# Gate logits of a finished block: products on GpSimd with sums on ScalarE in place of transposes and products on PE

## The edit

For blocks 0 to 5, `turn_x2` on PE and the copies of its results on ScalarE go. In their place GpSimd multiplies, at steps 3 to 14, two rows-by-column products per step: the 128x320 tile of `x2` times one column of `w_gate`, spread over all partitions (24 products per block: 3 tiles times 8 experts). ScalarE sums each of them along its row in the step after, by an activation with an accumulated output, before that step's relu. Four buffers lie between the two. The columns of `w_gate` are turned once by a DMA through DRAM and spread to the 128 partitions by another (1.3 MB) into space of `raw`, which the experts' weights need later. The loop over the batches is written out, so that all indices and semaphore counts are constants.

```diff
-    TURN_AT = 3
-    LOGITS_AT = TURN_AT + 9
-    CHOOSE_AT = LOGITS_AT + 3
+    TERMS_AT = 3
+    CHOOSE_AT = TERMS_AT + TB * E // 2
...
+    TERMS = 4
...
+    (gate_cols, terms), end = at(raw_at + 4 * RING_AT * PC, ("gate_cols", (P, E, DM), F32), ("terms", (P, TERMS, DM), F32))
...
             half((0, 0), None)
             half((0, TB), 0)
-            with eng.Fori(0, B - 1) as b:
-                half((b + 1, 0), b * 2 + 1)
-                half((b + 1, TB), b * 2 + 2)
+            for b in range(1, B):
+                half((b, 0), b * 2 - 1)
+                half((b, TB), b * 2)
             half(None, BLOCKS - 1)
...
+            sp.dma_start(gate_rows_e, w_gate.rearrange("k e -> e k"), allow_slow_non_contiguous=True).then_inc(gate_turned, 16)
+            load_tile(1, 0)
+            sp.wait_ge(gate_turned, 16)
+            sp.wait_ge(lo_split, NFP)
+            sp.dma_start(gate_cols[:, :, :].rearrange("p e k -> p (e k)"), gate_rows_e.rearrange("e k -> (e k)").partition_broadcast(P)).then_inc(gate_cols_in, 16)
-            for n in range(NC, 2 * NC - 1):
+            for n in range(NC + 1, 2 * NC - 1):
                 load_tile(n // NC, n % NC)
-            with sp.Fori(0, B - 2) as b:
+            for b in range(B - 2):
...
             sp.wait_ge(ordered, 1)
+            sp.wait_ge(logit_done, TB * E * (BLOCKS - 2))
             expert = expert_labelled(sp, 0)
...
@@ GpSimd, at each step after glo and scatter
+                        if later and tiles is not None and TERMS_AT <= step < CHOOSE_AT:
+                            make_terms(m, step, block_par(tiles))
...
+            def make_terms(m, step, par):
+
+                if m == 1 and step == TERMS_AT:
+                    pool.wait_ge(gate_cols_in, 16)
+                for k in range((step - TERMS_AT) * 2, (step - TERMS_AT) * 2 + 2):
+                    n = (m - 1) * TB * E + k
+                    j, e = k // E, k % E
+                    pool.wait_ge(x2_copied, (m - 1) * TB + j + 1)
+                    need(pool, logit_done, n + 1 - TERMS)
+                    pool.tensor_tensor(terms[:, n % TERMS, :], x2[:, par, j, 0:DM], gate_cols[:, e, :], ALU.mult).then_inc(term_ready, 1)
...
@@ ScalarE
-            def take_turned(m, step):
-
-                k = step - TURN_AT
-                act.wait_ge(h_ready, m * NF + step + 1)
-                if step < LOGITS_AT:
-                    act.copy(x2T[:, k // 3, k % 3, :], bank_h[step % 2][:, BT:BT + P]).then_inc(turn_copied, 1)
-                else:
-                    j = step - LOGITS_AT
-                    act.wait_ge(hot_ready, m)
-                    act.copy(logit_sums[:, j, :], bank_h[step % 2][:, BT:BT + E]).then_inc(logits_copied, 1)
+            def sum_terms(m, step):
+
+                act.wait_ge(hot_ready, m)
+                for k in range((step - TERMS_AT) * 2, (step - TERMS_AT) * 2 + 2):
+                    n = (m - 1) * TB * E + k
+                    j, e = k // E, k % E
+                    act.wait_ge(term_ready, n + 1)
+                    act.activation(terms[:, n % TERMS, :], terms[:, n % TERMS, :], ACT.Copy, accum_out=logit_sums[:, j, e:e + 1]).then_inc(logit_done, 1)
...
                         ghi(m, step - 1)
-                        if prev and tiles is not None and TURN_AT <= step < CHOOSE_AT:
-                            take_turned(m, step)
+                        if prev and tiles is not None and TERMS_AT < step <= CHOOSE_AT:
+                            sum_terms(m, step - 1)
...
@@ VectorE
                     if prev and tiles is not None and step == CHOOSE_AT:
-                        dve.wait_ge(logits_copied, (m - 1) * TB + TB)
+                        dve.wait_ge(logit_done, m * TB * E)
                         top_of(m - 1)
...
@@ PE
-                if not (static(m) and m in (0, BLOCKS - 1)) and TURN_AT <= f < CHOOSE_AT:
-                    ins = turn_x2(m, f, m_par)
...
-            def turn_x2(m, f, m_par):
-
-
-                spare = bank_h[f % 2][:, BT:BT + P]
-                if f < LOGITS_AT:
-                    j, n = (f - TURN_AT) // 3, (f - TURN_AT) % 3
-                    pe.wait_ge(x2_copied, (m - 1) * TB + j + 1)
-                    return pe.transpose(spare, x2[:, m_par, j, n * P if n < 2 else DM - P:n * P + P if n < 2 else DM], ident[:, :])
-                j = f - LOGITS_AT
-                pe.wait_ge(wg_in, 32)
-                pe.wait_ge(turn_copied, (m - 1) * 9 + 3 * j + 3)
-                for n in range(3):
-                    ins = pe.matmul(spare[:, 0:E], x2T[:, j, n, :], wg[:, n, :], start=(n == 0), stop=(n == 2))
-                return ins
```

More of the change, by code:

```diff
@@ L129, in build @@
     assert end <= raw_at + 4 * RING_AT * PC
+    (gate_cols, terms), end = at(raw_at + 4 * RING_AT * PC, ("gate_cols", (P, E, DM), F32), ("terms", (P, TERMS, DM), F32))
+    assert end <= top[0]
     acts_at = top[0]
@@ L254, in alone @@
         def alone(b, c):
-            return static(b) and c == 1
+            return b == 0 and c == 1
         def mix_banks(b, c):
@@ L261, in bank_user @@
         def bank_user(b, c):
-            return max(nth(b, c) - 2, -1) + 1 if static(b) and c < TB else nth(b, c)
+            return max(nth(b, c) - 2, -1) + 1 if b == 0 and c < TB else nth(b, c)
         def run_blocks(eng, half):
@@ L303, in ffn_pieces_at @@
                 return [FIRST_AT.index(step)]
-            if static(m) and m == 0 and step in BLOCK0_AT:
+            if m == 0 and step in BLOCK0_AT:
                 return [FIRST_PIECES + BLOCK0_AT.index(step)]
@@ L380, in load_tile @@
                     rows = src.rearrange("b h (c p) d -> b c p h d", p=P)
-                    piece = rows[b, c] if static(b) else rows[bass.ds(b, 1), c].rearrange("b p h d -> p (b h) d")
-                    sp.dma_start(dst, piece).then_inc(tile_in[par], 16)
-                if not (static(n) and n < 2):
+                    sp.dma_start(dst, rows[b, c]).then_inc(tile_in[par], 16)
+                if not (n < 2):
                     load_forget(b, c)
@@ L552, in half @@
                             pool.wait_ge(tile_in[par], b * (64 * NC // 2) + 64 * (c // 2 + 1))
-                            if static(n) and n == 0:
+                            if n == 0:
                                 pool.wait_ge(gate_act, 3)
@@ L568, in half @@
                     if m is not None:
-                        later = not (static(m) and m == 0)
+                        later = not (m == 0)
                         if step == SCATTER_AT and later:
@@ L667, in ghi @@
             def ghi(m, f):
-                if static(m) and m * NF + f < 0:
+                if m * NF + f < 0:
                     return
@@ L718, in half @@
             def half(tiles, m):
-                prev = m is not None and not (static(m) and m == 0)
+                prev = m is not None and not (m == 0)
                 for step in range(NF):
@@ L744, in half @@
                             split_xhi(b, c)
-                        if d == 0 and not (static(n) and n == 0):
+                        if d == 0 and not (n == 0):
                             start_tile(b, c)
@@ L830, in square @@
                 dve.wait_ge(relu_ready, m * NF + f + 1)
-                if static(m) and m == BLOCKS - 1 and f >= 1:
+                if m == BLOCKS - 1 and f >= 1:
                     dve.wait_ge(last_glo, f)
@@ L1267, in mix @@
                 before = bank_user(b, c)
-                if static(n) and n == 0 and d == 2:
+                if n == 0 and d == 2:
                     pe.wait_ge(gate_act, 5)
-                if static(b) and c < TB and d in (2, 3):
+                if b == 0 and c < TB and d in (2, 3):
                     keep_busy(bank_o[1], 5)
@@ L1275, in mix @@
                     need(pe, probs_ready, before * 2)
-                    need(pe, state_updated, ndstate(b, before if static(b) and c < TB else c) * 2)
+                    need(pe, state_updated, ndstate(b, before if b == 0 and c < TB else c) * 2)
                     need(pe, y_summed, before)
@@ L1320, in mix, with first_product @@
                     ins.then_inc(xT_ready, 1)
[L1322 removed]
+            def first_product(m, f, blk):
                 if f == 0:
                     pe.wait_ge(x_split, m * TB + TB)
[L1325 removed]
+                if m == 0:
                     pe.wait_ge(lo_split, win_pieces(f))
@@ L1331, in first_product @@
                             lambda j: win_lo[:, j, cols], False)
-                if not (static(m) and m in (0, BLOCKS - 1)) and TURN_AT <= f < CHOOSE_AT:
-                    ins = turn_x2(m, f, m_par)
-                if not (static(m) and m == 0) and f == RANKS_AT:
+                if not (m == 0) and f == RANKS_AT:
                     pe.wait_ge(consts2, 2)
@@ L1395, in second_product @@
                     pe.wait_ge(glo_ready, m * NF + f + 1)
-                if static(m) and m == 0:
+                if m == 0:
                     pe.wait_ge(lo_split, wout_pieces(f))
@@ L1415, in half @@
```

(2 more changed lines are left out.)

27 lines of the change are left out of this document (13 added, 14 removed).

## What the kernel has to compute

```python
# 1. recurrence over the sequence: B, H, S, D = 4, 8, 768, 40, computed in the kernel by chunks of 128 steps
C = f * C + i * outer(v, k);  n = f * n + i * k
y = sigmoid(o_gate) * (C @ q) / max(|n . q|, 1)
# 2. dense layer: x (3072, 320), w_in (320, 2048), w_out (2048, 320)
x = relu(x @ w_in) ** 2 @ w_out
# 3. one of 8 experts for each token: w_gate (320, 8), w1 (8, 320, 1024), w2 (8, 1024, 320)
logits = x @ w_gate                      # (3072, 8)
e = argmax(logits);  p = softmax(logits)[e]
out = p * (relu(x @ w1[e]) @ w2[e])
```

## Where the time went without the edit

| what | value |
|---|---|
| time, median of 3 runs | 825.23 us (824.93 to 827.45) |
| the profiled execution's own time | 821.93 us |
| its span | 820.1 us |
| PE busy | 778.8 us (95%) |
| GpSimd (POOL) busy | 360.5 us (44%) |
| ScalarE (ACT) busy | 264.9 us (32%) |
| VectorE (DVE) busy | 524.7 us (64%) |

### Profiler output for the unedited kernel

The page is one execution under the profiler, slowest core; times in us unless marked ns, Lnnn a source line. Parts: engine busy times, 40 slices in busy tenths (PEclk is TensorE's granted clock), DMA queues, the critical chain, the costliest instruction groups (busy, mean ns, idle before and its releaser), DMA issues.

```text
span 820.1 us, 17374 instructions
## 1 busy us (share of the span) xinstructions
PE 778.8 (95%) x5334; PEld 740.7 (90%) x5335; DVE 524.7 (64%) x1076; ACT 264.9 (32%) x594; POOL 360.5 (44%) x330
## 2 busy tenths in 40 slices
PE   7869899999999999999999999998999999999994
PEld 7869899999998999999999999998889898999983
DVE  5556775556565557555656556576876778677772
ACT  3134335335335335335433433444000112021330
POOL 4327755324533433532533433246310354348792
PEclk9779999999999999999999999999999999999998
DMA  9876933333332432332433400535321071515640
GB/s 170 165 172 131 206 73 59 59 58 60 88 59 39 95 56 41 81 60 44 88 59 59 87 1 1 180 108 156 117 66 28 19 217 54 164 24 191 189 149 24
DMA packets 154390, 75.76 MB, mean 92 GB/s; under 512 B 108015, under 2 KB 148463, under 8 KB 154320
## 3 DMA queue, kind: packets, MB, share of 16 engines
q1 hardware_dynamic: 142128, 48.86, 29.4%
q10 hardware_dynamic: 9120, 17.30, 7.0%
q0 software_dynamic: 3072, 8.68, 2.9%
HBM read 62.89 MB, written 13.18 MB: 93 GB/s over the span
## 4 chain that ended last, share of the span: by engine, by line
PE 79%; DVE 8%; issue 5%; ACT 3%; POOL 2%; DMA 1%; POOLq 0%; DVEq 0%; ACTq 0%; SPq 0%
PE bank_h L1238 19%; PE bank_o L1405 17%; PE bank_o L1485 10%; PE bank_h L1460 7%; PE bank_b L1300 5%; PE bank_h L1464 4%; PE bank_c L1305 2%; PE bank_c L1292 2%; PE bank_a L1311 2%; PE bank_h L1384 1%; PE bank_a L1474 1%; PE bank_b L1474 1%; PE bank_a L1280 1%; POOL expert_w L543 1%; PE bank_c L1319 1%
## 5 line engine op out<-in xcount | busy, mean ns | idle before, releaser
L596 POOL TENSOR_TENSOR g_lo<-g,g_hi 128x384 fp32r<-128x384 f32 x111 | 120.5, 1086 | 221.7 <-ACT g_hi L673 220.2
L543 POOL TENSOR_TENSOR expert_w<-raw,expert_w 128x1024 fp32r<-128x1024 f32 (+2 forms) x48 | 105.2, 2218 | 110.8 <-ACT expert_w L644 110.5
L673 ACT CAST g_hi<-g 128x384 fp32r<-128x384 f32 x128 | 66.0, 516 | 235.7 <-DVE g L836 232.0
L1405 PE MATMUL bank_o<-wout_hi,g_hi 128*128 128x320 f32 x384 | 128.1, 334 | 5.3 <-POOL g_lo L596 3.0
L1405 PE MATMUL bank_o<-wout_hi,g_lo 128*128 128x320 f32 x384 | 118.6, 309 | 0.0
L1405 PE MATMUL bank_o<-wout_lo,g_hi 128*128 128x320 f32 x384 | 118.4, 308 | 0.0
L1485 PE MATMUL bank_o<-expert_w,hT_hi 128*128 (+1 forms) x448 | 101.4, 314 | 4.6 <-DVE hT_lo L1170 2.9
L644 ACT CAST expert_w<-raw 128x1024 fp32r<-128x1024 f32 (+2 forms) x48 | 44.0, 979 | 186.4 <-PE bank_h L1464 126.5
L836 DVE TENSOR_TENSOR g<-relu 128x384 f32<-128x384 f32 x128 | 77.3, 604 | 18.2 <-ACT relu L733 11.2
L1405 PEld LDWEIGHTS bank_o<-wout_hi,g_hi 128*128 128x128 f32 x384 | 72.3, 188 | 9.6 <-POOL g_lo L596 3.6
L1485 PEld LDWEIGHTS bank_o<-expert_w,hT_hi 128*128 128x128 f32 x448 | 74.0, 188 | 5.7 <-issue 5.7
(11 more groups left out here) (269 smaller groups left out, 1636.7 us busy)
## 6 DMA issues: line engine op xcount, KB each, us to landing
forget_bc<-forget_rows SPq DMA_DIRECT2D x48, 256.0 KB, 4.4
raw<-in_moe_w_dram ACTq DMA_DIRECT2D x12, 512.0 KB, 4.0
raw<-in_moe_w_dram ACTq DMA_DIRECT2D x12, 480.0 KB, 6.0
ex_x<-regions SPq DMA_DIRECT2D x28, 192.0 KB, 2.3
q_in<-in_q_dram SPq DMA_DIRECT2D x24, 160.0 KB, 3.3
k_in<-in_k_dram SPq DMA_DIRECT2D x24, 160.0 KB, 3.9
v_in<-in_v_dram SPq DMA_DIRECT2D x24, 160.0 KB, 4.3
o_in<-in_o_gate_dram SPq DMA_DIRECT2D x24, 160.0 KB, 4.3
```

Of the source, the lines that this page charges most:

```text
L543: pool.tensor_tensor(lo, raw[0:rows, slot, 0:cols], hi[0:rows].bitcast(F32), ALU.subtract).then_inc(lo_split, 1)
L596: pool.tensor_tensor(g_lo[:, r, :], g[:, s, :], g_hi[:, r, :].bitcast(F32), ALU.subtract).then_inc(glo_ready, 1)
L673: act.copy(g_hi[:, r, :], g[:, s, :]).then_inc(ghi_ready, 1)
L1405: ins = pe.matmul(bank_o[j][:, 0:DM], part[:, r, t], w[:, f, :], start=(f == 0 and n == 0), stop=(f == NF - 1 and n == 2))
```

## On the chip

The kernel now needs 0.73% more time.

| | median us | range us | runs |
|---|---|---|---|
| before | 823.8 | 821.15 to 827.45 | 8 |
| after | 830.21 | 827.01 to 833.55 | 8 |

The ratio of after to before is 1.0073, with a 95% interval of 1.0047 to 1.0098: the change made the kernel slower by about 6 us. The profiled execution took 833.55 us, its span 831.4 us. It is the slowest of the eight, and its span is 11.3 us longer than that of the profile before, where the medians differ by 6.4 us: the profiles show where the time went, but make the loss look larger than the timed runs do. The prediction had been 813 us, faster.

A forecast was written before the change was run, and what follows sets the result against it. The prediction took PE to set the main loop's pace, with other engines waiting for it. It summed 825 - 19.5 (work leaving PE) + 8 (leaking delays) to 813 us, range 801 to 829 us.

The forecast's parts named there:

- the leak: Main loop: delay from new GpSimd and ScalarE work that the two-step lag does not absorb; 1 to 1.5 us per block, 8 us.
- PE sets the pace: Main loop: PE busy 79.70 and 80.38 of 81 us; removing 54 transposes and 108 product records wins about 19.5 us.
- Writing the loop out is nothing: Loop over the batches: writing it out in full was taken to cost or win nothing.
- Sizes of the new work: Each block: GpSimd products about 0.9 us, ScalarE sums at least 0.45 us; GpSimd about 71% busy, ScalarE nearly 60%.
- this lag: Main loop: two-step lag absorbs most delay from overfull steps; 1 to 1.5 us per block leaks through, 8 us in all.
- The average load decides: Main loop: neither engine is full on average; a scatter step of 5.9 us against about 4 us is mostly absorbed.
- The turned gate columns arrive while earlier work runs: Turning of the gate columns: they arrive during earlier work; no cost was charged.
- The strongest way to end slower: Sums and products before relu and low part hold PE 0.4 us at 72 steps: 29 us lost, about 834 us; slower 0.21.

## Afterwards

### Why the prediction was wrong

The prediction was 813 us: 19.5 us won on PE, less 8 us for what leaks through from the new work on GpSimd and ScalarE, and nothing for the DMA that turns the gate columns. Measured: 830.21 against 823.8 us, ratio 1.0073. Two steps failed. The main one is the leak: with the transposes gone and neither products nor sums in their place a block took 61.17 us, with both of them 64.81 us. That is 3.6 us per block, about 22 us over six blocks where 8 had been charged, and more than the 18.4 us that PE had won, so that no gain was left. The other is the DMA of 10 KB that turns the columns, which was never priced: put into the kernel before with its result unused, it cost 8.3 us. It made a loss of what would have been near a draw; with the columns turned by PE instead, the time was 1.0028 of the kernel before.

- *PE sets the pace, and what leaves it is worth its distance in the queue: 19.5 us for six blocks, 3.25 each.* Right. With the transposes and logit products gone and nothing in their place, a block took 61.17 us, against 64.23 us with them and the loop written out: 3.06 us.
- *Writing the loop out is nothing.* Right for the time: alone it made 0.9984 of the kernel before (0.9955 to 1.0013). In the profile it shortened a block by 0.8 us (65.04 to 64.23), which the timed runs neither confirm nor rule out; without it the steady blocks of the kernel after would look worse against the kernel before, and not equal.
- *Sizes of the new work: 0.9 us per product, at least 0.45 us per sum, GpSimd at 71%, ScalarE at nearly 60%.* Right: 0.96 and 0.47 us in the profile, 73% and 71% in two stretches, 55% and 56%. The mean of 0.96 us hides two sizes, 0.74 to 0.92 us for a product with nothing of VectorE beside it and 1.06 to 1.80 us beside a square alone or a scan.
- *The second product is two steps behind the first, and this lag absorbs most; 1 to 1.5 us per block leak through, 8 us in all.* This is the term that failed in the steady part, at 3.6 us per block. It is not ScalarE's own work: 23 of the 24 sums, with no products, left the block at 61.17 us. The products without sums made it 63.99. Memsets that keep GpSimd nearly as busy but read nothing made it 62.94, so about 1.8 us come with the full queue (low parts late behind scatters and products) and about 1.0 us with a cost that the prediction did not have at all: VectorE and GpSimd block each other. The split is rough, as with memsets 11 squares were still blocked by low parts, at 1.22 us each. A square of VectorE that overlapped a product took 1.01 us instead of 0.54, and `probs`, which VectorE makes for PE, came late behind such squares. Together products and sums cost another 0.8 us, of which up to half is a stretch of lower clock in one block. PE's weight loads show both parts in the kernel after: in 4.6 blocks they waited 6.2 us for the low part, 5.8 us for `probs` and 3.5 us for the tile that VectorE writes, 3.4 us per block, and for none of these in the kernel before.
- *The average load decides, since single overfull steps are absorbed.* Wrong in the step of the three scatters (the indirect DMAs by which GpSimd sends the rows of a block to their experts), named in the prediction at 5.9 us and judged harmless. With the columns turned by PE, the even deal of two products per step took 826.37 us; dealing the same 24 products out by the room in each step, none beside the scatters, took 819.55, and keeping them out of the step after as well 815.86 us, 1.07% faster than the kernel before.
- *The turned gate columns arrive while earlier work runs.* Wrong, and it was never priced. The DMA that turns `w_gate` moves 2560 single elements, and the loads of the next tile stood behind it for about 30 us; the load of q landed 28.7 us after its issue. PE ran dry for 4.0 us and then worked at spacings of 0.27 instead of 0.15 us until the granted clock was full again. That DMA alone, put into the kernel before with its result unused, cost 8.3 us (ratio 1.0101). In the kernel after, turning the columns by three PE transposes instead brought the first two blocks in 8.8 us earlier in the profile, 5.2 us of it in block 1, but only about 3.7 us by the timed ratios, 1.0073 to 1.0028. How much of the whole loss it made is known only between these. The Trainium skill, page "DMA: Bandwidth & Descriptors", section "Specifications", asks for transfers of at least 512 bytes for full rate; these were of 4 bytes, and the trace agrees, with 1, 5, 9, 17 and 28 GB/s moved in the five stretches of 4 us from 103 to 123 us, while the DMA engines were busy for 0.55 to 1.12 of the time.
- *The strongest way to end slower: sums and products, in line before relu and low part, hold PE by 0.4 us at each of 72 steps.* The direction was right, the mechanism half: the low part was held by the products, but putting the relu ahead of the sums changed nothing (64.67 us per block). Nor was the loss even: PE's weight loads waited for a low part 6 times in 4.6 blocks, and moving products away from the step of the scatters, where the distance of relus had risen from 3.8 to 6.3 us, and then from the step after, won 6.8 and 3.7 us. That the time came near the 834 us of this rival is luck, as it came from fewer, longer waits and the DMA.

In figures: the prediction had -19.5 + 8 = -11.5 us. With 6 x 3.06 = 18.4 us won, 6 x 3.6 = 22 us leaked and 3.7 to 8.8 us for the turning DMA, the sum is +7 to +12 us; the profiled executions differ by 11.3 us in span, the timed medians by 6.4 us.

Open: what exactly the rest is with the products dealt out best (63.36 us against 61.17). VectorE's lateness can make such a loss (doubled squares on VectorE alone took a block from 61.17 to 63.48 us), but a smaller delay spread evenly (4.5 us per block) cost only 0.35 us, and no run took the conflict away while the products stayed. A part of such differences may be the clock: the profiles show one stretch of about 4 us at a mean granted clock of 0.57 in blocks 2 to 5 of the kernel after (296 to 300 us) and of the best deal (243 to 247 us), and none in the kernel before and in the one with neither; no run priced them. A spread of 1.3 MB to all partitions remains in every version that makes products; its own price was not measured.

### What to carry to other kernels

Work moved off a full engine is worth its distance there (3.06 us per block here, as predicted), but the engine that takes it has to be read step by step: an in-order queue that is 71% full on average and overfull beside three scatters gave all of it back, and dealing the same work out by the room in each step, with the columns turned by PE, made a gain of 1.07% from a loss of 0.73%. Before giving GpSimd operations that read SBUF, look at what VectorE does at the same time with two SBUF inputs, since an engine that got no work can become the late one. A one-time DMA of single elements was priced here by its count of elements and by the loads that queued behind it, not by its bytes.

### What the runs showed of the hardware

- A DMA of 2560 elements of 4 bytes kept the loads behind it waiting for about 30 us; one issue of a 160 KB load behind it took 12.66 us in one kernel and 25.39 us in another, instead of 0.4 us.
- A VectorE product of 128x384 took 0.54 us alone and 1.01 us on average beside a GpSimd product; on one partition instead of 128 the GpSimd product took the same 0.86 us and slowed it as much (1.07 us). Under GpSimd memsets 21 of 23 took 0.53 to 0.56 us; the other two, which began in the last 0.03 us of a GpSimd operation that reads, took 0.95 and 1.84 us. A GpSimd product beside one of VectorE's scans took 1.66 to 1.80 us, with nothing of VectorE beside it 0.74 to 0.92.
- GpSimd took 1.11 us for a product of 320 elements with one operand at a stride of eight, and 0.87 us with both in a row.
- Two ScalarE copies of together 2560 elements per partition with a strided input took 5.09 us.
- A sum on ScalarE is two records, 0.47 us and 0.19 us, but the next sum starts 0.47 us after the last.
- Three scatters hold GpSimd for 3.6 us (279.41 to 282.98), about 1.0 us each and 0.3 us between two.
- After 4 us of idle time PE's products ran at nearly twice the spacing (0.27 instead of 0.15 us) for about 4 us, at a mean granted clock of 0.58.
